# Dealing a second layer's accumulation matmuls between seven products: runs of 7, 4, 7, 4, 7, 7 in place of 4, 4, 7, 4, 10, 7

## The diff under test

Other runs of y between the same products.

The number of matmuls, their operands, and the order within the products and within the y's do not change. `add_y2(g, a, b)` emits y matmuls a to b - 1 of group g.

```diff
             for g in range(1, GROUPS):
                 product(g, 0)
                 product(g, 1)
-                add_y2(g - 1, 0, 4)
+                add_y2(g - 1, 0, 7)
                 product(g, 2)
-                add_y2(g - 1, 4, 8)
+                add_y2(g - 1, 7, 11)
                 product(g, 3)
-                add_y2(g - 1, 8, 15)
+                add_y2(g - 1, 11, 18)
                 product(g, 4)
-                add_y2(g - 1, 15, 19)
+                add_y2(g - 1, 18, 22)
                 product(g, 5)
-                add_y2(g - 1, 19, 29)
+                add_y2(g - 1, 22, 29)
                 product(g, 6)
                 add_y2(g - 1, 29, 36)
             add_y2(GROUPS - 1, 0, 36)
```

## The computation

```python
def _moe2_ref(x, w_in, w_out):      # x: 4608 x 512, w_in: 512 x 2048, w_out: 2048 x 512
    h = x @ w_in
    beta = 1.0
    neg = h <= -beta
    pos = h >= beta
    g = np.where(pos, h, np.where(neg, 0.0, (h + beta) ** 2 / (4.0 * beta)))
    return (g @ w_out).astype(np.float32)
```

## Baseline

| | before |
|---|---|
| time, median of 3 runs | 1684.44 us (1683.78 to 1687.66) |
| profiled execution, its own time | 1683.51 us |
| span of the profiled execution | 1681.7 us |
| PE (TensorE matmul) busy | 1668.5 us, 99% |
| PEld (TensorE weight load) busy | 1428.0 us, 85% |
| DVE (VectorE) busy | 872.0 us, 52% |
| ACT (ScalarE) busy | 664.1 us, 39% |
| POOL (GpSimd) busy | 246.0 us, 15% |
| chain that ended last | PE 96%, DVE 1%, DMA 1%, POOL 1% |

### Its profile

One profiled execution on the slowest core, in us unless ns is written; L12 is line 12 of the kernel. 1 busy time (PEld: TensorE's weight loads), 2 busy tenths in 40 slices (PEclk: granted clock), 3 DMA queues, 4 the chain that ended last, 5 costly groups with the idle time before them and its releaser, 6 DMA issues.

```text
span 1681.7 us, 22876 instructions
## 1 busy us (share of the span) xinstructions
PE 1668.5 (99%) x8438; PEld 1428.0 (85%) x8438; DVE 872.0 (52%) x1416; ACT 664.1 (39%) x1231; POOL 246.0 (15%) x373
## 2 busy tenths in 40 slices
PE   8999999999999999999999999999999999999999
PEld 7788888888888888888888898888989888989888
DVE  6766455464463554644353566545446446446443
ACT  4433222222222222222244656445545545545544
POOL 4513002012020020300033652000000000000000
PEclk9999999999999999999999999999999999999999
DMA  7432112022120121210122644544644544644541
GB/s 192 107 80 85 27 49 58 8 58 50 39 62 10 47 58 38 63 34 13 63 63 81 238 151 150 188 121 119 188 125 119 189 119 119 194 114 122 156 116 63
DMA packets 166767, 163.02 MB, mean 97 GB/s; under 512 B 86080, under 2 KB 102464, under 8 KB 166656
## 3 DMA queue, kind: packets, MB, share of 16 engines
q1 hardware_dynamic: 161136, 143.46, 30.4%
q0 software_dynamic: 5520, 18.09, 2.9%
HBM read 127.93 MB, written 33.55 MB: 96 GB/s over the span
## 4 chain that ended last, share of the span: by engine, by line
PE 96%; DVE 1%; DMA 1%; POOL 1%; SPq 1%; ACT 0%; issue 0%; ACTq 0%
PE y_banks L722 8%; PE y_banks L724 8%; PE y_banks L723 8%; PE h_ps L703 8%; PE h_ps L704 8%; PE h_ps L708 8%; PE h_ps L757 7%; PE h_ps L756 7%; PE h_ps L759 7%; PE y_banks L784 5%; PE y_banks L786 5%; PE y_banks L782 5%; PE a_banks L782 3%; PE a_banks L784 3%; PE a_banks L786 3%; PE a_banks L649 2%
## 5 line engine op out<-in xcount | busy, mean ns | idle before, releaser
L930 DVE TENSOR_TENSOR act_buf<-h_ps,act_buf 128x512 f32<-128x512 f32 x144 | 99.5, 691 | 353.8 <-ACT act_buf L1157 353.8
L1157 ACT ACTIVATE act_buf<-h_ps 128x512 f32<-128x512 f32 x144 | 86.1, 598 | 462.1 <-PE h_ps L708 459.4
L703 PE MATMUL h_ps<-x_hi,wi_hi 128*128 128x512 f32 x576 | 228.4, 397 | 2.6 <-DVE act_buf L930 2.6
L722 PE MATMUL y_banks<-g_hi,wo_hi 128*128 128x512 f32 x576 | 229.4, 398 | 0.1
L756 PE MATMUL h_ps<-c_hi,w_ring 128*128 128x384 f32 x672 | 225.9, 336 | 1.1 <-DVE h L1008 1.1
L757 PE MATMUL h_ps<-c_hi,w_ring 128*128 128x384 f32 x672 | 225.8, 336 | 0.0
L704 PE MATMUL h_ps<-x_hi,wi_lo 128*128 128x512 f32 x576 | 224.8, 390 | 0.0
L724 PE MATMUL y_banks<-g_hi,wo_lo 128*128 128x512 f32 x576 | 224.8, 390 | 0.0
L723 PE MATMUL y_banks<-g_lo,wo_hi 128*128 128x512 f32 x576 | 224.7, 390 | 0.0
L759 PE MATMUL h_ps<-c_lo,w_ring 128*128 128x384 f32 x672 | 171.0, 335 | 0.0
L1014 DVE SCALAR_TENSOR_TENSOR r<-h,r 128x384 f32<-128x384 f32 x144 | 87.1, 605 | 133.2 <-ACT r L1224 133.2
(11 more groups left out here) (155 smaller groups left out, 2666.5 us busy)
## 6 DMA issues: line engine op xcount, KB each, us to landing
w_ring<-w_sums SPq DMA_DIRECT2D x280, 256.0 KB, 2.7
w_sums<-w_ring SPq DMA_DIRECT2D x56, 256.0 KB, 2.1
x_raw<-x_scratch SPq DMA_DIRECT2D x6, 1536.0 KB, 8.1
ring<-in_moe_w_out SPq DMA_DIRECT2D x32, 256.0 KB
x_scratch<-y_buf POOLq DMA_DIRECT2D x32, 256.0 KB, 2.8
ring<-in_v SPq DMA_DIRECT2D x56, 144.0 KB
ring<-in_q SPq DMA_DIRECT2D x496, 16.0 KB
ring<-in_k SPq DMA_DIRECT2D x52, 144.0 KB
```

What stands on the lines that cost most here:

```text
L703: e.matmul(bank, wi_hi[:, f, c, :], x_hi[:, n % 2, c, :], start=c == 0, stop=False)
L722: e.matmul(y_ps[m], wo_hi[:, f, part], hi, start=first, stop=False)
```

## Expected

The prediction took TensorE to bound the second layer, so reordering saves nothing; 1684.44 us plus some 0.4 us of waits at block boundaries and in the first block gave about 1684.8 us, range 1682.8 to 1688.0 us.

## Timing with the edit

About level: a run takes 0.31% more time than it did.

The changed kernel takes 1689.75 us (median of 9 runs, 1687.39 to 1691.96) where the kernel before takes 1684.33 us (9 runs, 1683.22 to 1687.66). The ratio is 1.0031, with a 95% interval of 1.0021 to 1.0041: the change costs some 5.4 us.

A forecast was written before the change was run, and what follows sets the result against it.

The forecast's parts named there:

- TensorE bounds the stage: Second layer: TensorE busy for all 200.00 us of a 200 us window, so another order of the same matmuls saves nothing.
- a new order can only open waits: Second layer: dealing the same matmuls in another order can save nothing on TensorE without idle time, only open a wait.
- the products p2 to p5 move 0.69 us later while p6 stays: Each group: three y matmuls go ahead of p2, shifting p2 to p5 by 0.69 us; p5-p6 gap falls to 1.62 us.
- h22 keeps 0.41 us to spare: Gap from p5 to p6: h22 ends at 1213.48 us, p6 could start at 1213.62 us, due at 1214.03 us.
- the term for the block edges and the first block: Where VectorE has extra work, in first block and at block boundaries: a few 0.1 us waits, some 0.4 us in all.
- The feared way to slower: h22's chain stretches by 0.56 us; p6 waits 0.15 us in 47 groups, 7 us, giving 1691.5 us; slower by over 0.3%: 0.10.

## Afterwards

### Why the prediction was wrong

The main cause: in the last of a block's eight groups, wherever another block follows (five groups), VectorE prepares two operands for the next block ahead of h21. So h22, the intermediate value that the seventh product p6 waits for, was ready with only 0.36 us to spare (0.50 us, less 0.14 us from its end to the start that it releases), and the change took 0.69 us. In these five groups TensorE then waits 0.35 us for h22 and some 0.2 us for h12, which the next group's first product p0 waits for, plus 0.08 us at each stop; with the two groups behind each edge, which have extra work too, this makes 4.4 us. Three runs show it. With the old deal back in the ten edge groups alone the kernel took 1683.37 us, the second layer's stretch 746.80 us against 746.66 us before. With the new deal in those ten groups alone it took 1688.82 us, the stretch 751.09 us against 751.11 us with the whole change. With one VectorE step of 0.87 us moved from ahead of h21 to behind h22, and the ScalarE step that reads its output from ahead of ScalarE's steps on h22 to behind them, it took 1684.81 us, the stretch 747.49 us. This last run shows what delayed h22; h12's delay there also runs through ScalarE's step, and the two weren't tried apart.

Point by point:

- That TensorE bounds the stage and that a new order can only open waits was nearly right: TensorE was busy for all of a 200 us window before. But 25 ordinary groups became 0.02 us shorter each (15.61 us against 15.63 us): the six matmuls of p6 took 1.043 us instead of 1.066 us. Why they ran slower in the old place wasn't tried.
- That the products p2 to p5 move 0.69 us later while p6 stays, and that h22 keeps 0.41 us to spare, was right in ordinary groups: the gap from p5 to p6 became 1.62 us, and h22 had 0.42 us to spare.
- The step that failed is the term for the block edges and the first block: "a few waits of 0.1 us, some 0.4 us in all". It measured 4.93 us (3.16 us in the last groups of blocks, 0.85 us in the first and 0.36 us in the second groups of the next, 0.56 us in the first block), 4.45 us after the gain of the other groups. The kind of place was named rightly, but the slack was read in one ordinary group and carried over; the trace of the kernel before had the edge group's rows, with h22 0.50 us ahead of p6 instead of 1.24 us. The rest stood there, too: what must move 0.69 us and signal in 0.14 us needs 0.83 us, and h12 ended 0.24 us ahead of the next p0 in the last groups of blocks, 0.75 us in the groups behind them and 0.83 us in groups 1 to 6. In the 25 ordinary groups h12 waited for p6 itself, 0.86 us ahead of p0, and didn't move.
- The feared way to slower, one more VectorE step of 0.56 us in the chain of work up to h22 in all 47 groups, was the right mechanism in five groups: there the delay was 0.74 us (1.24 less 0.50 us). The forecast of 1691.5 us for it lies near the measured 1689.75 us by luck: it counted 47 waits of 0.15 us, and there were five of 0.35 us with what hangs on them.
- About 1 us of the measured 5.4 us isn't explained by the second layer. The kernel with the new deal in the edge groups alone has the same stretch, 751.09 us, and took 1688.82 us, 0.9 us less than the changed kernel. The granted clock differs: seven of nine runs of the changed kernel had a mean granted clock under 1.000, against three of ten of that one. At equal mean clock the changed kernel's median lies above that of the later runs of the kernel before by 3.8 us (1.000; 2 runs and 10), 4.8 us (0.999; 3 and 11), 2.5 us (0.998; 2 and 2) and 5.0 us (0.997; 2 and 3). This fits 4.45 us and a different mix of clocks, but so few runs don't prove it. That the change makes a lower clock more frequent isn't shown: 16 of 26 runs of the kernel before had it.

### What to carry to other kernels

Before moving work that fills a gap, find the smallest slack over all the repetitions, not that of a typical one: the groups in which another engine does extra work (first, last, around a store) decide, and five of 48 carried most of this loss. A gap on the bounding engine that looks larger than needed may be sized for exactly those groups. Where one loop body must serve both kinds, deal the filler differently in the edge groups, or move the extra work off the chain; either took back at least 3.6 of the 4.45 us here.

### What the runs showed of the hardware that was not expected

- A wait of TensorE can be invisible as idle time. A 512-column matmul's record lasts 0.39 us, but the next matmul starts 0.23 us after its start, so up to 0.16 us of waiting shows as "busy". The view of waits gave 0.9 us for h22 where the starts give 5 x 0.35 = 1.75 us of waiting, and no row for the waits of p0 at the block edges and in groups 2 to 7 (its one row for p0, 1.1 us, is the start of group 1, as before the change). The Trainium skill, "Perfetto Trace Analysis", section "Tensor Engine Instruction (MATMUL, LD_WEIGHTS)", says that the end of a TensorE record is estimated and not observed. No run here tests that; what the rows show is that records overlap their successors by 0.16 us. In a dense stream, read starts.
- A stop costs more than the wait: after it, the second matmul of the product started 0.25 us after the first, where 0.17 us is usual, and the six matmuls took 1.12 to 1.14 us in place of 1.04 us.
- From the end of VectorE's record to the start of the matmul that waited for it, 0.14 to 0.15 us passed at p6 and at p0 alike.
